# A first tile of half the size in a kernel of chunked attention and two expert layers

### Which function is being tuned?

```python
attn = softmax(q_c @ k_c.T / sqrt(64))        # in chunks of 64 tokens, divided by (sum + 1e-9)
x = (attn @ v_c) as (2304, 512)
g = s * relu(x @ w1_in) ** 2 + b              # 512 -> 2048
x = g @ w1_out                                # 2048 -> 512
h = x @ w2_in
g = h * tanh(log1p(exp(h)))                   # h itself where h > 20
out = g @ w2_out
```

### Which lines change?

Tile 0 has 256 tokens and the four others 512. Layer 2 takes tile 0 last, so its last tile has 256 tokens, as before. Units 0 to 3 work on half as many tokens, and 16 full units follow in place of 14. GpSimd makes the low part of five pieces of layer 1's weights (the up pieces 3 to 7) and scales the probabilities of the first five full units. The low part of piece 0 is divided between VectorE and GpSimd. Fewer products of zeros are issued at the start. In the last step block 0 gets all its products before block 1, and block 1 is copied and stored in two halves from two queues.

```diff
-WARM_UP = 9
+WARM_UP = 7
-TILES = [(0, 512), (512, 512), (1024, 256), (1280, 512), (1792, 512)]
+TILES = [(0, 256), (256, 512), (768, 512), (1280, 512), (1792, 512)]
-LAYER2_ORDER = [0, 1, 3, 4, 2]
+LAYER2_ORDER = [1, 2, 3, 4, 0]
+EARLY_PAIRS = TILES[0][1] // UNIT
+UNITS = EARLY + NATT - EARLY_PAIRS
+SCALED_BY_GPSIMD = range(EARLY, EARLY + 5)
-VALUES_STEP = dict(zip(range(EARLY, NATT), [5, 8, 11, 14, 17, 21, 25, 29, 35, 42, 49, 53, 57, 61]))
+VALUES_STEP = dict(zip(range(EARLY, UNITS), [5, 8, 11, 14, 18, 22, 26, 30, 34, 38, 42, 46, 50, 54, 58, 61]))
+LOW_BY_GPSIMD = [i for i in range(SPLIT_BEFORE, FIRST_OF_LAYER2) if PIECE_ORDER[i][0] == "in" and PIECE_ORDER[i][1] >= 3]
...
+                hi = up_hi[:, 0, 2:KD, :].bitcast(F32)
+                nc.gpsimd.tensor_tensor(up_lo[:, 0, 2:KD, :], raw[RAW_SLOT[0]][:, 2:KD, :], hi,
+                                        ALU.subtract).then_inc(w_split_first_b, 1)
+
+            def w_lo(i):
+                pool.wait_ge(w_hi_done, i + 1)
+                j = PIECE_ORDER[i][1]
+                nc.gpsimd.tensor_tensor(up_lo[:, j, :, :], raw[RAW_SLOT[i]], up_hi[:, j, :, :].bitcast(F32),
+                                        ALU.subtract).then_inc(w_split_gpsimd, 1)
...
+            def scale_rows(k):
+                probs = sets[0]["probs"].rearrange("p a (i n) -> p a i n", i=KD)
+                inv = row_inv[:, :].rearrange("p (a i) -> p a i", a=2)
+                pool.wait_ge(sum_done, 3 * k + 3)
+                nc.gpsimd.tensor_tensor(probs, probs, inv.unsqueeze(3).to_broadcast([P, 2, KD, CHUNK]),
+                                        ALU.mult).then_inc(probs_ready, 1)
...
+            for f in range(KF):
+                if (0, f) in SPLIT_AT and SPLIT_AT[0, f] in LOW_BY_GPSIMD:
+                    w_lo(SPLIT_AT[0, f])
+                if f in SOFTMAX_AT and SOFTMAX_AT[f] in SCALED_BY_GPSIMD:
+                    scale_rows(SOFTMAX_AT[f])
...
                 hi_products(n, 0, h, 0)
-                hi_products(n, 0, h, 1)
-                pe.wait_ge(g_ready, n + 1)
-                first = lo_product(n, 0, h, 0)
-                if n == END:
-                    first.then_inc(y_ready, 1)
+                if n < END:
+                    hi_products(n, 0, h, 1)
+                    pe.wait_ge(g_ready, n + 1)
+                    lo_product(n, 0, h, 0)
+                else:
+
+                    pe.wait_ge(g_ready, n + 1)
+                    lo_product(n, 0, h, 0).then_inc(y_ready, 1)
+                    hi_products(n, 0, h, 1)
                 lo_product(n, 0, h, 1).then_inc(down_done, 1)
...
             att_scores(1, 1)
-            hold_clock(5)
+            hold_clock(3)
             att_scores(2, 2)
-            hold_clock(13)
+            hold_clock(6)
...
             att_transpose(1, 1)
-
-            pe.wait_ge(centred, 4)
-            hold_clock(2)
             att_values(1, 1)
...
+            def w_lo_first():
+                dve.wait_ge(w_hi_done, 1)
+                hi = up_hi[:, 0, 0:2, :].bitcast(F32)
+                nc.vector.tensor_tensor(up_lo[:, 0, 0:2, :], raw[RAW_SLOT[0]][:, 0:2, :], hi,
+                                        ALU.subtract).then_inc(w_split_first_a, 1)
...
             def normalise(k):
                 sums_of_rows(k)
-                scale_rows(k)
+                if k not in SCALED_BY_GPSIMD:
+                    scale_rows(k)
...
             centre(2, 2)
+            w_lo_first()
             centre(3, 3)
...
-                    if T == 0 and (T, f) in SPLIT_AT:
+                    if T == 0 and (T, f) in SPLIT_AT and SPLIT_AT[T, f] not in LOW_BY_GPSIMD:
                         w_lo(SPLIT_AT[T, f])
```

More of the change, by code:

```diff
@@ L40 @@
 EARLY = KD
-assert EARLY * UNIT == TILES[0][1]
+EARLY_PAIRS = TILES[0][1] // UNIT
+UNITS = EARLY + NATT - EARLY_PAIRS
+assert EARLY_PAIRS * UNIT == TILES[0][1]
+SCALED_BY_GPSIMD = range(EARLY, EARLY + 5)
 W_CAP = float(np.exp(20.0) * (np.exp(20.0) + 2.0))
-VALUES_STEP = dict(zip(range(EARLY, NATT), [5, 8, 11, 14, 17, 21, 25, 29, 35, 42, 49, 53, 57, 61]))
+VALUES_STEP = dict(zip(range(EARLY, UNITS), [5, 8, 11, 14, 18, 22, 26, 30, 34, 38, 42, 46, 50, 54, 58, 61]))
+assert len(VALUES_STEP) == UNITS - EARLY
 SCORES_STEP = {k: VALUES_STEP.get(k - 1, 2) for k in VALUES_STEP}
@@ L90, with build @@
               for i in range(len(PIECE_ORDER))]
+LOW_BY_GPSIMD = [i for i in range(SPLIT_BEFORE, FIRST_OF_LAYER2) if PIECE_ORDER[i][0] == "in" and PIECE_ORDER[i][1] >= 3]
 LOADS_AFTER = {i: [j for j in range(len(PIECE_ORDER)) if RAW_BEFORE[j] == i] for i in range(len(PIECE_ORDER))}
-def build(nc, qk_in, v_in, w1_in, w1_out, gate_scale, gate_bias, w2_in, w2_out, out):
+def build(nc, qk_early, qk_in, v_early, v_in, w1_in, w1_out, gate_scale, gate_bias, w2_in, w2_out, out):
     ctx = ExitStack()
@@ L167, in build, with early_blocks, early_rows, early_values_of @@
         BANKS_LATER = 3
+        def early_blocks(x):
+            return x[:, :, 0:EARLY_PAIRS * CHUNK].rearrange("p a (i n) -> p a i n", i=EARLY_PAIRS)
+        def early_rows(x):
+            return x.rearrange("p (a i) -> p a i", a=2)[:, :, 0:EARLY_PAIRS]
+        def early_values_of(banks):
+            return att_banks[banks][:, :, 0:P]
         def values_of(banks):
@@ L183, in build @@
         w_hi_done = sem("w_hi_done")
-        w_split_first = sem("w_split_first")
+        w_split_first_a = sem("w_split_first_a")
+        w_split_first_b = sem("w_split_first_b")
         w_split = sem("w_split")
+        w_split_gpsimd = sem("w_split_gpsimd")
         scores_ready = sem("scores_ready")
@@ L243, in columns, with split_of @@
             return width(T) * len(steps_of(T)[n - KF * T])
+        def split_of(i):
+            if i in LOW_BY_GPSIMD:
+                return w_split_gpsimd, LOW_BY_GPSIMD.index(i) + 1
+            return w_split, i - sum(j < i for j in LOW_BY_GPSIMD)
         def evicted(T, d):
@@ L250, in evicted @@
                 return y_act, 2 * NT + KD * (T - NT) + d + 1
-            return y_dve, 2 * NT + 1
+            return y_dve, 2 * NT + 2
         def block_of(T, b):
@@ L268, in load_qk @@
                     sp.wait_ge(scores_ready, k if k > EARLY else 1)
-                sp.dma_start(sets[which]["qk"], qk_in[k, :, :, :]).then_inc(qk_loaded[which], 16)
+                if k < EARLY:
+                    sp.dma_start(sets[which]["qk"][:, 0:4 * EARLY_PAIRS, :], qk_early[k, :, :, :]).then_inc(qk_loaded[which], 16)
+                else:
+                    sp.dma_start(sets[which]["qk"], qk_in[k - EARLY, :, :, :]).then_inc(qk_loaded[which], 16)
             def load_v(k, which=0):
@@ L273, in load_v @@
                     sp.wait_ge(att_ready, k if k > EARLY else 1)
-                sp.dma_start(sets[which]["v"], v_in[k, :, :, :].rearrange("p (a i) n -> p a i n", a=2)).then_inc(v_loaded[which], 16)
+                if k < EARLY:
+                    sp.dma_start(sets[which]["v"][:, :, 0:EARLY_PAIRS, :],
+                                 v_early[k, :, :, :].rearrange("p (a i) n -> p a i n", a=2)).then_inc(v_loaded[which], 16)
+                else:
+                    sp.dma_start(sets[which]["v"], v_in[k - EARLY, :, :, :].rearrange("p (a i) n -> p a i n", a=2)).then_inc(v_loaded[which], 16)
             def load_piece(i):
@@ L279, in load_piece @@
                 if RAW_BEFORE[i] == 0:
-                    sp.wait_ge(w_split_first, 1)
+                    sp.wait_ge(w_split_first_a, 1)
+                    sp.wait_ge(w_split_first_b, 1)
                 elif RAW_BEFORE[i] is not None:
-                    sp.wait_ge(w_split, RAW_BEFORE[i])
+                    sp.wait_ge(*split_of(RAW_BEFORE[i]))
                 sp.dma_start(raw[RAW_SLOT[i]], src[j, :, :, :]).then_inc(raw_loaded[RAW_SLOT[i]], 16)
@@ L312, in _ @@
                     step = KF * T + f
-                    if step in SCORES_AT and SCORES_AT[step] + 1 < NATT:
+                    if step in SCORES_AT and SCORES_AT[step] + 1 < UNITS:
                         load_qk(SCORES_AT[step] + 1)
-                    if step in VALUES_AT and VALUES_AT[step] + 1 < NATT:
+                    if step in VALUES_AT and VALUES_AT[step] + 1 < UNITS:
                         load_v(VALUES_AT[step] + 1)
@@ L322, in _ @@
                     store(T, b)
-            store(2 * NT - 1, 1)
-            sp.wait_ge(out_stored, 16 * ((NT - 1) * KD + 2))
+            sp.wait_ge(y_dve, 2 * NT + 1)
+            sp.dma_start(out_rows(2 * NT - 1, 1)[:, 0, :], block_of(2 * NT - 1, 1)[:, 0, :]).then_inc(out_stored, 16)
+            sp.wait_ge(out_stored, 16 * ((NT - 1) * KD + 3))
         @block.gpsimd
@@ L363, in att_scores @@
                 s = scores_of(which if k < EARLY else BANKS_LATER)
-                for i in range(KD):
+                pairs = EARLY_PAIRS if k < EARLY else KD
+                for i in range(pairs):
                     for a, c in ((0, 0), (1, 1), (0, 1), (1, 0)):
@@ L368, in att_scores @@
```

(92 more changed lines are left out.)

10 lines of the change are left out of this document (5 added, 5 removed).

### What did one profiled run look like?

One profiled execution on the slowest core, in us unless ns is written; L12 is line 12 of the kernel. 1 busy time (PEld: TensorE's weight loads), 2 busy tenths in 40 slices (PEclk: granted clock), 3 DMA queues, 4 the chain that ended last, 5 costly groups with the idle time before them and its releaser, 6 DMA issues.

```text
span 835.3 us, 12105 instructions
## 1 busy us (share of the span) xinstructions
PE 828.8 (99%) x4997; PEld 695.1 (83%) x4997; DVE 537.5 (64%) x881; ACT 350.4 (42%) x592; POOL 6.2 (1%) x10
## 2 busy tenths in 40 slices
PE   8999999999999999999999999999999999999998
PEld 7888888888998888888888888888888888888896
DVE  6756653435546333345558888878787779777876
ACT  4534342223323222333454545544454446444553
POOL 2000000000000000000000000000000000000000
PEclk9999999999999999999999999999999999999999
DMA  9542211001111100012220000100010000000010
GB/s 333 185 128 87 90 39 38 12 27 38 40 39 38 38 14 1 1 47 89 91 76 1 26 25 1 51 0 1 1 51 0 1 1 25 26 1 1 1 51 25
DMA packets 16950, 36.42 MB, mean 44 GB/s; under 512 B 1664, under 2 KB 7552, under 8 KB 16896
## 3 DMA queue, kind: packets, MB, share of 16 engines
q1 hardware_dynamic: 16624, 35.40, 12.4%
q10 hardware_dynamic: 272, 0.26, 0.1%
HBM read 30.93 MB, written 4.72 MB: 43 GB/s over the span
## 4 chain that ended last, share of the span: by engine, by line
PE 98%; DVE 1%; DMA 0%; issue 0%; DVEq 0%
PE pre L446 16%; PE pre L448 16%; PE pre L447 16%; PE sums L466 8%; PE sums L468 8%; PE sums L467 8%; PE sums L483 8%; PE sums L482 8%; PE sums L487 8%; PE pre L398 1%; PE pre L368 1%; PE pre L380 1%; DMA area<-qk_dram 0%; DVE row_max L785 0%; PE pre L412 0%; DVE acts L788 0%
## 5 line engine op out<-in xcount | busy, mean ns | idle before, releaser
L446 PE MATMUL pre<-x_hi,up_hi 128*128 128x512 f32 (+1 forms) x632 | 233.8, 370 | 0.0
L448 PE MATMUL pre<-x_hi,up_lo 128*128 128x512 f32 (+1 forms) x632 | 232.4, 368 | 0.0
L447 PE MATMUL pre<-x_lo,up_hi 128*128 128x512 f32 (+1 forms) x632 | 232.3, 368 | 0.0
L843 DVE SCALAR_TENSOR_TENSOR area<-area,s_col 128x512 f32<-128x512 f32 (+1 forms) x80 | 55.9, 698 | 194.1 <-ACT area L647 193.8
L647 ACT ACTIVATE area<-pre 128x512 f32<-128x512 f32 (+1 forms) x80 | 44.3, 553 | 226.2 <-PE pre L448 224.7
L446 PEld LDWEIGHTS pre<-x_hi,up_hi 128*128 128x128 f32 x632 | 119.1, 188 | 19.9 <-ACT area L647 0.3
L448 PEld LDWEIGHTS pre<-x_hi,up_lo 128*128 128x128 f32 x632 | 119.1, 188 | 19.8
L447 PEld LDWEIGHTS pre<-x_lo,up_hi 128*128 128x128 f32 x632 | 119.2, 189 | 19.6
L466 PE MATMUL sums<-g_hi,down_hi 128*128 128x512 f32 (+1 forms) x320 | 119.2, 373 | 0.0
L468 PE MATMUL sums<-g_hi,down_lo 128*128 128x512 f32 (+1 forms) x320 | 117.9, 368 | 0.0
L467 PE MATMUL sums<-g_lo,down_hi 128*128 128x512 f32 (+1 forms) x320 | 117.8, 368 | 0.0
(11 more groups left out here) (83 smaller groups left out, 859.8 us busy)
## 6 DMA issues: line engine op xcount, KB each, us to landing
area<-qk_dram SPq DMA_DIRECT2D x16, 512.0 KB, 3.7
area<-w_in_dram SPq DMA_DIRECT2D x12, 512.0 KB, 3.5
area<-w_out_dram SPq DMA_DIRECT2D x10, 512.0 KB, 3.3
out_dram<-acts SPq DMA_DIRECT2D x17, 256.0 KB, 2.2
area<-v_dram SPq DMA_DIRECT2D x15, 256.0 KB, 4.0
acts<-w_out_dram SPq DMA_DIRECT2D x6, 512.0 KB, 6.3
acts<-w_in_dram SPq DMA_DIRECT2D x4, 512.0 KB, 6.7
acts<-qk_dram SPq DMA_DIRECT2D x2, 512.0 KB, 5.3
```

The lines of the kernel that those rows point to most:

```text
L446: nc.tensor.matmul(y, w_hi, xh, start=d == 0, stop=False)
L447: nc.tensor.matmul(y, w_hi, xl, start=False, stop=False)
L448: last = nc.tensor.matmul(y, w_lo, xh, start=False, stop=d == KD - 1)
L843: nc.vector.scalar_tensor_tensor(out=h, in0=h, scalar=s_col[:, 0:1], in1=h, op0=ALU.mult, op1=ALU.mult).then_inc(gate_done, 1)
```

### What were the times without the change?

| | before |
|---|---|
| time, median of 3 runs (lowest to highest) | 837.01 us (837.0 to 837.28) |
| profiled execution | 837.13 us, span 835.3 us |
| PE busy | 828.8 us (99% of the span) |
| DVE busy | 537.5 us (64%) |
| ACT busy | 350.4 us (42%) |
| POOL busy | 6.2 us (1%), all in the first 17 us |
| DMA, 0 to 4.75 us, 4.75 to 15.42 us, 15.42 to 23.62 us | 177, 397, 360 GB/s |
| granted TensorE clock in those stretches | 1.00, 1.00, 1.00 |

### Faster or slower?

Run time went up by 0.85%.

The changed kernel took 844.22 us (median of 4 runs, 844.01 to 844.93) against 837.0 us: ratio 1.0085, 95% interval 1.0073 to 1.0097. The profiled execution took 844.4 us with a span of 842.6 us, 7.3 us longer than before.

What follows compares the result with a forecast made beforehand. TensorE, busy 99% of the span, was taken to bound the kernel, with its products unchanged. From 837.0 us, minus 0.2 (start), minus 0.2 (last step), plus 2.6 (tile 0 stalls) gave 839.2 us; range 834.8 to 841.8 us.

Steps and rivals of the forecast that it cites:

- slower: Whole kernel: the case of a longer time than before, beyond the within-0.2% case; chance 0.43.
- the stalls before the transpositions in tile 0: Tile 0: four full units' softmax chains outlast TensorE's 4.3 us of products, 0.6 us or more each, about 2.6 us together.
- the start: Up to up step 2: it begins 7.2 us earlier, but more work remains behind it; net gain 0.2 us.
- The work that moves behind up step 2: Behind up step 2: half of two steps' products, 2.9 us, and two more full attention units, about 2.05 us each.
- The last step: End of the kernel: storing in halves gives perhaps 0.2 us.
- The way to a faster kernel that the prediction named: TensorE dense from 10.5 us, start yields 2 us, transpositions do not wait: 834.6 us; faster by over 0.2% had chance 0.25.

### Why was the prediction wrong?

Forecast were 839.2 us, a range of 834.8 to 841.8 us and "slower" as the likeliest case; measured were 844.22 us. The direction was right, and so was the mechanism of the stalls before the transpositions in tile 0. Three terms were off: these stalls (2.6 us forecast, 4.2 measured), a wait that the sum did not have (1.9 us), and the start (0.2 us of gain forecast, 1.7 of loss measured).

- **The main cause is TensorE's waiting in tile 0: 6.1 us of the span's 7.3 us.** Steps of 256 tokens give a full unit's softmax only 36 products of 0.12 us, 4.3 us, between the next step's products and its transposition. In the second unit of tile 0 the chain needs 5.3 us, because the weight copy (1.05 us) and a low part stand ahead of the exponential and the row sums in the engines' queues. With the attention put ahead of the weights in these queues and all else kept, the waits fell from 6.1 to 1.0 us, and tile 0's same 622 products took 47.73 us in place of 53.05. So a chain too long for the shortened step, in this order of the queues, is shown as the cause. That kernel took 839.28 us and was still no faster than the one before (837.09).
- **The failed step: "four units so stall TensorE by 0.6 us or a little more, about 2.6 us together".** The prediction said that a low part of GpSimd or VectorE "comes between", but gave it no time in the sum. In the second unit VectorE's low part held the row sums back by 0.65 us. In the third an addition of 0.17 us took 1.24 beside GpSimd's low part, and TensorE stood for 1.5 us. GpSimd's scaling was put at 1.04 us, which is what it takes alone (1.05); it took 1.17 beside VectorE's scaled square. The four waits came to 4.2 us.
- **What the prediction missed altogether is that GpSimd and VectorE shut each other out.** It took GpSimd's work as running beside VectorE's. A scaled square (VectorE's step in the gate, 0.48 us) took 2.42 us while GpSimd made a low part of 2.37 us, and TensorE waited 1.9 us for the gate behind it. With both tasks given back to VectorE the waits in tile 0 were 2.8 us and the kernel took 840.88 us: GpSimd's part made 3.3 of the 6.1 us (the 1.9, and 1.4 of the four waits), the short step without it the other 2.8. Either task given back by itself saved little: with the scalings back the waits were 4.6 us and the time 844.31 us, with the low parts back 4.9 and 843.24 us.
- **With long steps the same exclusion cost nothing.** GpSimd's tasks put on the kernel with 512 tokens in the first tile took 836.95 us against 837.09, though an addition of 0.17 us took 1.23 there. The steps are twice as long, and the delay stays off the path.
- **The start was taken too early.** The first up product was put at 10.5 to 11 us and came at 12.74, and up step 2 at 16.4 and came at 18.28: the miss lies ahead of the first up product. The work that moves behind up step 2 was right (7.0 us forecast and measured). The start's estimate counted the engines' operations and had no term for the landing of data. Piece 0 was ready at 9.48 us (9.92 before) and the last early unit's data at 10.15 us, for which TensorE stood 1.4 us. So the start lost 7.0 - 5.34 = 1.7 us where 0.2 us of gain stood. This loss is that of one execution: with the same instructions at the start, the kernel with the attention ahead had piece 0 at 7.97 us and up step 2 at 16.78. Why the landings differ so is not shown. With later loads held back both landings came 1.1 to 1.2 us earlier, but within that scatter, and the time did not fall (844.56 us). What the start could gain stays open.
- **The last step gave 0.4 us** from the last copy to the end of the span (4.07 to 3.64 us), for 0.2 forecast.

The way to a faster kernel that the prediction named, a dense start and no waiting transposition (834.6 us; its terms, 2 us from the start and 0.2 from the last step, give 834.8), failed on both counts: the first up product came at 12.74 us, not 10.5, and all four transpositions waited.

### What carries over to other kernels?

When a tile is halved, list the chains that cross engines within a step and compare each with what TensorE then has to do meanwhile; a chain that took more than half of the old step no longer fits. Here the order within the queues helped more (waits of 1.0 us) than the choice of engine (2.8 us with both tasks on VectorE). Moving work from VectorE to GpSimd frees VectorE only for operations that the two can run side by side; look in the trace for VectorE operations that grow to the length of GpSimd's. A shorter start has to be worked out from the landings of its transfers as well as from the engines' operations, and a landing that comes earlier in one execution is no effect until executions of the same code have been compared: here they lay up to 1.7 us apart.

### What did the runs show of the hardware?

VectorE's operations with two operands in SBUF waited for GpSimd to finish; those that read PSUM, and a reduction of one operand in SBUF, did not. The row sum of the third unit kept its time (0.69 us) beside a low part on GpSimd, and the addition behind it, on 8 columns only, took 1.24 us and ended 0.02 us after that low part. Beside a GpSimd operation of 2.41 us, from 34.63 us on in the changed kernel's timeline, a row maximum and a centring that read the scores from PSUM kept their times:

```profile
34.63 2.41 POOL L377 TENSOR_TENSOR up_lo<-area,up_hi 128x1024 fp32r<-128x1024 f32 x1 [3.99 <-ACT up_hi L653]
34.64 0.68 DVE L855 TENSOR_REDUCE row_max<-pre 128x8 f32<-128x512 f32 x1
35.36 0.69 DVE L857 TENSOR_TENSOR area<-pre,row_max 128x512 f32<-128x512 f32 x1
```

It goes both ways. With the attention ahead of the weights, a scaling on GpSimd that came up 0.16 us after a low part on VectorE took 1.91 us in place of the 1.05 that one took alone:

```profile
35.91 1.17 DVE L824 TENSOR_TENSOR down_lo<-acts,down_hi 128x1024 fp32r<-128x1024 f32 x1
...
36.07 1.91 POOL L391 TENSOR_TENSOR area<-area,row_inv 128x512 f32<-128x512 f32 x1 [2.22 <-DVE row_inv L877]
```

It ended 0.90 us after the low part. In the changed kernel each scaling of 1.17 us ended 0.90 us after a scaled square on VectorE that had begun 0.16 to 0.17 us before it, as the second unit's at 41.09 us did (scaled square from 40.93 to 41.36 us); so the 1.17 us are the same exclusion.

The Trainium skill says the same in "SBUF — State Buffer", section "Who interferes with whom": a VectorE instruction with two SBUF inputs contends with a GpSimd instruction that reads SBUF, because its second input comes through a read interface that the two share; the lock is exclusive, issue order decides which one is blocked, and on trn2 a reduction never contends. With that the trace agrees: 2.42 us for 0.48 us in one direction, 1.91 for 1.05 in the other, and 0.69 us for the reduction from SBUF.

In the kernels with fewer products of zeros at the start, TensorE's clock fell in some executions; the kernel before had a mean granted clock of 0.999 or 1.000 in all runs beside these. Of ten runs of the kernel with the attention ahead, the five with a mean granted clock of 0.999 or 1.000 took 837.6 to 838.7 us, and the three with 0.994 to 0.996 took 841.3 to 841.7 us. In the run with the later loads held, the clock was at 0.50 between 12 and 14 us; TensorE had stood for 0.62 us of the 2 us between 8 and 10 and for 0.56 us of the 2 us after that. But in the changed kernel it stood longer in these stretches (1.29 and 0.71 us), and the clock stayed at 1.00 through the start; so these stretches alone do not tell when it falls. That the removed products are the reason was not tried by putting them back. The 844.22 us of the changed kernel do not rest on it: three of its four runs had a mean clock of 1.000 and took 844.0 to 844.4 us.
